# Queries and keys of an attention stage loaded in 768-byte pieces and laid in head order by VectorE and GpSimd

## What was changed

The DMAs of q and k take three neighbouring tokens of a head as one piece (768 bytes) into new buffers, qload and kload. VectorE (q) and GpSimd (k) copy each chunk from there into the order that TensorE turns, in a qraw and a kraw of one quad each. TensorE waits for these copies, and its turns write PSUM with a step of three. Eight slabs instead of ten fit before the end of attention, and they are loaded at other pairs; GpSimd splits the two halves of a slab behind two different pairs, and x's first block behind pairs 13 and 14 instead of 14. ScalarE's split of slab 4 moves back in the last period, and two register loads of VectorE move ahead of the experts' first low part.

```diff
-        NWA = 10
+        NWA = 8
-        qraw = alloc(att, "qraw", [P, 2, NCH, ROW, 2, D])
-        kraw = alloc(att, "kraw", [P, 2, NCH, ROW, 2, D])
+        qload = alloc(att, "qload", [P, 2, NCH, 2, ROW, D])
+        qraw = alloc(att, "qraw", [P, NCH, ROW, 2, D])
+        kload = alloc(att, "kload", [P, 2, NCH, 2, ROW, D])
+        kraw = alloc(att, "kraw", [P, NCH, ROW, 2, D])
-        LOAD_SLAB = (2, 4, 6, 8, 12, 12, 13, 13, 14, 14)
+        LOAD_SLAB = (3, 5, 7, 9, 12, 13, 14, 15)
-        def rows_of(x, g, s, h):
+        def token_rows(x, g, s, h):
             return bass.AP(tensor=x.tensor, offset=x.offset + (4 * g + 2 * s + h) * S * D,
-                           ap=[[D, D], [D * D, NCH * ROW], [1, D]])
+                           ap=[[ROW * D, D], [D * ROW * D, NCH], [1, ROW * D]])
-                wait(sp, turned, turned_no(g - 2, is_k, NCH - 1) if g >= 2 else 0)
+            def load_q(g):
+                wait(sp, q_laid, NCH * (g - 1))
+                for s in range(2):
+                    for h in range(2):
+                        sp.dma_start(qload[s * D:(s + 1) * D, g % 2, :, h, :, :].rearrange("p c r d -> p c (r d)"),
+                                     token_rows(q, g, s, h)).then_inc(raw_in[0][g % 2], 16)
...
                 if p:
                     load_windows(p)
-                if p // 2 + 2 < NQUAD:
-                    load_raw(p // 2 + 2, p % 2)
+                g = p // 2 + 2
+                if p % 2 == 0 and g < NQUAD:
+                    load_q(g)
                 if p + 1 < NPAIR:
                     load_pooled(p + 1)
+                if p % 2 == 0 and g < NQUAD:
+                    load_k(g)
...
+            def lay_k(g, c):
+                pool.wait_ge(raw_in[1][g % 2], 64 * (g // 2) + 64)
+                wait(pool, turned, turned_no(g - 1, 1, c) if g else 0)
+                pool.tensor_copy(kraw[:, c, :, :, :], kload[:, g % 2, c, :, :, :].rearrange("p h r d -> p r h d")
+                                 ).then_inc(k_laid, 1)
...
             def period(p):
                 normalise_local(p)
                 normalise_pooled(p)
+                lay_for(p + 1)
                 sum_v(p)
-                for j in slabs_lo(p):
-                    split_lo(j)
+                for which, done in ((0, w_lo_first), (1, w_lo)):
+                    for j in slabs_lo(p, which):
+                        pool.wait_ge(w_hi, j + 1)
+                        pool.tensor_tensor(w_part(j, which, 1), raw_part(j, which),
+                                           w_part(j, which, 0).bitcast(F32), ALU.subtract).then_inc(done, 1)
...
+                if p == SPLIT_X - 1:
+                    x_part_lo(0, range(NK // 2))
                 if p == SPLIT_X:
-                    x_part_lo(0)
+                    x_part_lo(0, range(NK // 2, NK))
...
             def last_period():
                 p = NPAIR - 1
-                split_hi(IN_ATT)
                 gate_exp(0, 0)
...
+                split_hi(IN_ATT)
+                gate_inverse(1, 1)
                 split_hi(IN_ATT + 1)
-                gate_inverse(1, 1)
...
+            def lay_q(g, c):
+                dve.wait_ge(raw_in[0][g % 2], 64 * (g // 2) + 64)
+                wait(dve, turned, turned_no(g - 1, 0, c) if g else 0)
+                dve.tensor_copy(qraw[:, c, :, :, :], qload[:, g % 2, c, :, :, :].rearrange("p h r d -> p r h d")
+                                ).then_inc(q_laid, 1)
...
                     add_up(p - 1, 2, LOC_BANK + 1, 0, GRP, GRP)
-
+                lay_for(p + 1)
...
+                pe.wait_ge((q_laid, k_laid)[is_k], NCH * g + c + 1)
                 raw = (qraw, kraw)[is_k]
-                if c == 0:
-                    pe.wait_ge(raw_in[is_k][g % 2], 64 * (g // 2) + 64)
-                out = bank(b, 2 * CH).rearrange("p (s r t) -> p s r t", s=2, r=ROW)
+                out = bank(b, 2 * CH).rearrange("p (s t r) -> p s t r", s=2, r=ROW)
                 for r in range(ROW):
-                    last = pe.transpose(out[:, :, r, :], raw[:, g % 2, c, r, :, :].rearrange("p h d -> p (h d)"), ident[:, :])
+                    last = pe.transpose(out[:, :, :, r], raw[:, c, r, :, :].rearrange("p h d -> p (h d)"), ident[:, :])
                 last.then_inc(turned, 1)
```

More of the change, by code:

```diff
@@ L248, in slabs_hi, with slabs_lo @@
             return [j for j in range(IN_ATT) if LOAD_SLAB[j] + 1 == p]
-        def slabs_lo(p):
-            return [j for j in range(IN_ATT) if LOAD_SLAB[j] + 2 == p]
+        def slabs_lo(p, which):
+            return [j for j in range(IN_ATT) if LOAD_SLAB[j] + 2 + which == p]
         SPLIT_X = 14
@@ L266, in build @@
         const_done = sem("const_done")
+        w_lo_first = sem("w_lo_first")
+        k_laid = sem("k_laid")
+        q_laid = sem("q_laid")
         cleared = sem("cleared")
@@ L406, in load_small, with load_k @@
                              ).then_inc(small_in, 16)
-            def load_raw(g, is_k):
-                raw, src = (kraw, k) if is_k else (qraw, q)
-                wait(sp, turned, turned_no(g - 2, is_k, NCH - 1) if g >= 2 else 0)
+            def load_q(g):
+                wait(sp, q_laid, NCH * (g - 1))
                 for s in range(2):
                     for h in range(2):
-                        sp.dma_start(raw[s * D:(s + 1) * D, g % 2, :, :, h, :].rearrange("p c r d -> p (c r) d"),
-                                     rows_of(src, g, s, h)).then_inc(raw_in[is_k][g % 2], 16)
+                        sp.dma_start(qload[s * D:(s + 1) * D, g % 2, :, h, :, :].rearrange("p c r d -> p c (r d)"),
+                                     token_rows(q, g, s, h)).then_inc(raw_in[0][g % 2], 16)
+            def load_k(g):
+                wait(sp, k_laid, NCH * (g - 1))
+                for s in range(2):
+                    for h in range(2):
+                        sp.dma_start(kload[s * D:(s + 1) * D, g % 2, :, h, :, :].rearrange("p c r d -> p c (r d)"),
+                                     token_rows(k, g, s, h)).then_inc(raw_in[1][g % 2], 16)
             def load_windows(p):
@@ L434, in load_slab @@
                 sp.dma_start(raw_part(j, 1), w_out[ds(j * P, P), :]).then_inc(s, 16)
-            load_raw(0, 0)
-            load_raw(0, 1)
-            load_raw(1, 0)
+            load_q(0)
+            load_k(0)
+            load_q(1)
             load_pooled(0)
             load_windows(0)
-            load_raw(1, 1)
+            load_k(1)
             for p in range(NPAIR):
@@ L538, in normalise_local @@
                         wait(pool, vsum, p)
-                        wait(pool, w_lo, sum(len(slabs_lo(n)) for n in range(p)))
-                        if p == SPLIT_X + 1:
-                            pool.wait_ge(x_lo, NK)
+                        pool.wait_ge(k_laid, NCH + sum(is_k for n in range(p + 1) for _, is_k, _ in turning(n)))
+                        wait(pool, w_lo_first, sum(len(slabs_lo(n, 0)) for n in range(p)))
+                        wait(pool, w_lo, sum(len(slabs_lo(n, 1)) for n in range(p)))
+                        wait(pool, x_lo, (p - SPLIT_X + 1) * (NK // 2))
                     pr = slice(e * 2 * SUB, (e + 1) * 2 * SUB)
@@ L559, in split_lo, with lay_for @@
                 last.then_inc(w_lo, 1)
+            def lay_k(g, c):
[3 more added lines that the diff above has]
+                                 ).then_inc(k_laid, 1)
+            def lay_for(p):
+                for g, is_k, c in turning(p):
+                    if is_k:
+                        lay_k(g, c)
             def period(p):
@@ L563, in period, with x_part_lo @@
                 normalise_pooled(p)
+                lay_for(p + 1)
                 sum_v(p)
-                for j in slabs_lo(p):
-                    split_lo(j)
-            def x_part_lo(i):
-                for kk in range(NK):
+                for which, done in ((0, w_lo_first), (1, w_lo)):
[3 more added lines that the diff above has]
+                                           w_part(j, which, 0).bitcast(F32), ALU.subtract).then_inc(done, 1)
+            def x_part_lo(i, parts=range(NK)):
+                for kk in parts:
                     pool.wait_ge(x_hi, i * NK + (kk + 1))
@@ L574, in _ @@
             pool.wait_ge(later_clear, 2)
+            for c in range(NCH):
+                lay_k(0, c)
+            lay_for(0)
             for p in range(NPAIR):
                 period(p)
+                if p == SPLIT_X - 1:
+                    x_part_lo(0, range(NK // 2))
                 if p == SPLIT_X:
-                    x_part_lo(0)
+                    x_part_lo(0, range(NK // 2, NK))
             for j in range(IN_ATT, NF):
@@ L897, in _, with lay_for @@
             dve.memset(ploc[:, :, LW:LW + 1], 1e-9)
+            def lay_q(g, c):
[3 more added lines that the diff above has]
+                                ).then_inc(q_laid, 1)
+            def lay_for(p):
+                for g, is_k, c in turning(p):
+                    if not is_k:
+                        lay_q(g, c)
```

(7 more changed lines are left out.)

## The program it belongs to

```python
def _attn_ref(q, k, v):                       # (4, 8, 576, 64)
    q_d, k_d, v_d = (t.reshape(B, H, S // 4, 4, D).mean(axis=3) for t in (q, k, v))
    out_up = np.repeat(softmax_attention(q_d, k_d, v_d), 4, axis=2)
    mask = np.abs(pos[:, None] - pos[None, :]) < 4
    out_local = softmax(np.where(mask, scale * q @ k.T, -1e9)) @ v
    return out_up + out_local
x = attn_out.transpose(0, 2, 1, 3).reshape(2304, 512)
h = x @ w_in                                  # 512 x 2048
x = (h * np.tanh(softplus(h))) @ w_out        # 2048 x 512
# then top-1 routing of 2304 tokens over 8 experts, 512 -> 1024 -> 512 each
```

## The kernel as it stood

| | |
|---|---|
| time, median of 3 runs (lowest to highest) | 858.07 us (857.1 to 860.08) |
| the profiled execution: its time, its span | 859.74 us, 857.9 us |
| busy: PE, DVE, ACT, POOL | 810.6, 450.0, 380.8, 192.6 us |
| moved by DMA | 51.43 MB |
| chain that ended last, whole span | PE 78%, SPq 11%, DVE 3%, DMA 3% |

### Profiler output for the unedited kernel

One profiled execution on the slowest core, in us unless ns is written; L12 is line 12 of the kernel. 1 busy time (PEld: TensorE's weight loads), 2 busy tenths in 40 slices (PEclk: granted clock), 3 DMA queues, 4 the chain that ended last, 5 costly groups with the idle time before them and its releaser, 6 DMA issues.

```text
span 857.9 us, 15745 instructions
## 1 busy us (share of the span) xinstructions
PE 810.6 (94%) x5243; PEld 705.8 (82%) x5244; DVE 450.0 (52%) x896; ACT 380.8 (44%) x754; POOL 192.6 (22%) x208
## 2 busy tenths in 40 slices
PE   5888998999999999999999999997999999999994
PEld 4777877899899899889989989986788888888883
DVE  6887685788565555555555556687731111111110
ACT  3565565676544544543454454561432222222221
POOL 2656576674100200010020020001211111111110
PEclk9899698999999999999999999997899999999998
DMA  9999999320000000000000002221521111111110
GB/s 145 157 175 151 163 153 202 85 79 1 37 1 1 1 37 0 0 37 0 0 37 0 0 0 85 67 84 38 197 73 49 37 49 37 47 37 42 44 37 15
DMA packets 87663, 51.43 MB, mean 60 GB/s; under 512 B 63936, under 2 KB 76736, under 8 KB 87616
## 3 DMA queue, kind: packets, MB, share of 16 engines
q1 hardware_dynamic: 84496, 40.87, 24.8%
q0 software_dynamic: 3120, 9.96, 3.5%
HBM read 41.38 MB, written 9.70 MB: 60 GB/s over the span
## 4 chain that ended last, share of the span: by engine, by line
PE 78%; SPq 11%; DVE 3%; DMA 3%; issue 2%; ACT 1%; POOL 0%; DVEq 0%; ACTq 0%; POOLq 0%
PE ps L1591 8%; PE ps L1473 8%; PE ps L1593 8%; PE ps L1592 8%; PE ps L1474 8%; PE ps L1475 8%; PE ps L1430 7%; PE ps L1435 7%; PE ps L1429 7%; SPq L414 5%; SPq L421 2%; PE ps L1614 2%; DMA vwin<-in_v_dram 2%; SPq L420 1%; PE ps L1490 1%
## 5 line engine op out<-in xcount | busy, mean ns | idle before, releaser
L753 ACT ACTIVATE Eb<-ps 128x384 f32<-128x384 f32 x96 | 47.0, 490 | 135.3 <-PE ps L1435 132.5
L1080 DVE TENSOR_SCALAR Tb<-Eb 128x384 f32<-128x384 f32 x96 | 43.0, 448 | 119.7 <-ACT Eb L753 119.7
L571 POOL TENSOR_TENSOR xl<-xT,xh 128x384 fp32r<-128x384 f32 x24 | 26.4, 1132 | 279.7 <-ACT xh L732 279.7
L1430 PE MATMUL ps<-xh,WA 128*128 128x384 f32 x240 | 81.5, 339 | 0.0
L1429 PE MATMUL ps<-xh,WA 128*128 128x384 f32 x240 | 81.0, 338 | 0.0
L1090 DVE TENSOR_TENSOR Eb<-Eb,Rb 128x384 f32<-128x384 f32 x96 | 57.8, 602 | 35.8 <-ACT Rb L760 35.5
L758 ACT ACTIVATE Rb<-Tb 128x384 f32<-128x384 f32 x96 | 50.5, 526 | 53.4 <-DVE Tb L1082 53.4
L1268 DVE TENSOR_TENSOR hTl<-ps,hTh 128x1024 fp32r<-128x1024 f32 x19 | 23.3, 1224 | 96.5 <-ACT hTh L839 96.5
L1473 PE MATMUL ps<-WA,gh 128*128 128x512 f32 x180 | 72.8, 404 | 0.5 <-DVE xT L986 0.5
L1475 PE MATMUL ps<-WA,gl 128*128 128x512 f32 x180 | 71.1, 395 | 0.0
L1474 PE MATMUL ps<-WA,gh 128*128 128x512 f32 x180 | 71.0, 394 | 0.0
(11 more groups left out here) (228 smaller groups left out, 1896.7 us busy)
## 6 DMA issues: line engine op xcount, KB each, us to landing
wsraw<-in_moe_w_dram SPq DMA_DIRECT2D x32, 256.0 KB, 3.2
qraw<-in_q_dram SPq DMA_DIRECT2D x32, 144.0 KB, 5.2
kraw<-in_k_dram SPq DMA_DIRECT2D x32, 144.0 KB, 5.5
vdraw<-in_v_dram SPq DMA_DIRECT2D x16, 288.0 KB
y_rows<-yrow SPq DMA_DIRECT2D x6, 768.0 KB, 3.6
vwin<-in_v_dram SPq DMA_DIRECT2D x32, 122.5 KB
Wraw<-in_moe_w_in_dram SPq DMA_DIRECT2D x10, 256.0 KB, 5.6
Wraw<-in_moe_w_out_dram SPq DMA_DIRECT2D x10, 256.0 KB, 7.3
```

What stands on the lines that cost most here:

```text
L1430: pe.matmul(dst, lo, xh[:, kk, :], start=False, stop=False)
```

## Timing with the edit

The edit saved 1.2% of the run time.

| | before | after |
|---|---|---|
| time, median (lowest to highest) | 859.08 us (857.1 to 860.64) | 848.13 us (844.81 to 850.19) |
| ratio after/before, 95% interval | | 0.9878 (0.9852 to 0.9904) |
| the profiled execution: its time, its span | 859.74 us, 857.9 us | 844.81 us, 843.0 us |

The kernel became faster by 8 to 13 us. The profiled execution of after is the fastest of its four (the other three took 848.08 to 850.19 us) and that of before lies in the upper half of its range. So the two traces differ by 14.9 us of span where the medians differ by 10.95 us, and a position read from one trace can lie some microseconds elsewhere in another execution.

What follows compares the result with a forecast made beforehand. The prediction took attention to be bound by DMA transfers in small packets, then by VectorE: 7 us less at its best rate, more if copies fill waits, taken as 12 us saved. It forecast 846 us, range 838 to 856.

Steps and rivals of the forecast that it cites:

- A transfer ends last before the change, and fewer packets end that: Attention to about 140 us: q/k packets fall from 36,864 to 12,288, a third less cost, so DMA falls behind TensorE and VectorE.
- The sum: Attention: 12 us saved in all, of which 7 us from VectorE at its best stretch's rate; later blocks unchanged.
- VectorE is the next limit: Attention, 20 to 140 us: 95.2 us of VectorE work with copies, at busy share 0.84, takes 113 us, 7 us less.
- The copies fall into VectorE's waits for scores: Attention: if VectorE's 24 copies, together 10.8 us, fill its waits for scores, more than 7 us is saved.
- GpSimd's copies fit beside its other work: Attention: GpSimd's 24 copies at 1.13 us each, 27 us, fit beside its 73.6 us of 120.
- The way to the other side: Attention: VectorE stays at 464 ns, taking 122 us instead of 120, and a late key stalls GpSimd: about 861 us; slower 0.10.
- The blocks after attention stay: After attention: these blocks are bound by TensorE and keep their time.

## Review

### Why the prediction was right

The main cause of the measured gain, 859.08 to 848.13 us, is the number of packets on the DMA engines during attention: with fewer of them, transfers that TensorE had to wait for came late less often. With the pieces alone put back to 256 bytes, and all else as changed, the kernel took 855.56 us, 0.9991 of before (0.9958 to 1.0024); with the slabs, the halves of x and the order of the splits at the end of attention alone as changed it took 857.51 us, 0.9994 of before (0.9974 to 1.0013). Neither differs from before by more than the runs resolve, while the whole change gives 0.9878 (0.9852 to 0.9904).

- **A transfer ends last before the change, and fewer packets end that.** Right. In the trace before, ScalarE waited 4.38 us for a weight slab and TensorE 2.75 us for a value window, at a DMA share of 1.11 from 20 to 140 us. After the change the share was 0.82, and the main queue took 167 us on each DMA engine instead of 213. Over all six traces it took 200 to 213 us with the small pieces and 167 to 175 us with the large ones. The Trainium skill, "DMA: Bandwidth & Descriptors", section "Specifications", gives 512 bytes as the least transfer for full rate; the trace agrees in direction: the same 51.43 MB took less engine time once 9.4 MB of them came in 768-byte instead of 256-byte pieces.
- **The sum.** 12 us were forecast, 10.95 us measured, and that this is so close is partly luck. Of the 12 us, 7 were VectorE's work at its best rate and 5 had no size of their own. It was summed as a smoother flow of work, but undisturbed pairs were as fast before (7.36 and 7.44 us) as after (7.56 us). In the trace before the loss was two gaps and what followed them: TensorE stood for 2.81 and 2.75 us, and then ran 114 matmuls in 13 us and 94 in 8 us at a granted clock of 0.53 and 0.58. At the pace after the change, 882 matmuls from 60 to 120 us or 14.7 a microsecond, these take 7.8 and 6.4 us. As an estimate that is 5.6 us of waiting and 6.8 us of slow clock, together 12.4 of the 13.5 us by which the feed-forward part starts earlier in the traces. The slow clock was no term of the prediction. The account is of the two traces, which lie 14.9 us apart; what the three slower executions of the kernel after lost, 3 to 5 us each, no trace shows.
- **VectorE is the next limit.** Half right, and its sizes were off. The copies took 540 to 545 ns, not 448, and VectorE kept 449 ns an instruction (55.68 us for 124 from 60 to 120 us), not 418. Against that it was busy 0.93 of this stretch, not 0.84, so its 226 instructions need 226 x 60 / 124 = 109 us where 113 were forecast; that the errors nearly cancel is luck. The pace of 7.56 us a pair does run through VectorE. But without its 24 copies a pair still takes 7.43 us and the kernel 847.35 us against 848.13: the chain through TensorE and ScalarE stands right behind.
- **The copies fall into VectorE's waits for scores.** Right, and it was for this that the prediction allowed more than 7 us. In the whole span VectorE waited 13.6 us for local scores before (first line) and 1.7 us after (second line); in the trace without the copies it is 10.6 us.

```profile
DVE lmax L942 <- PE ps L1329: 13.6, 14, 2.2
```

```profile
DVE lmax L987 <- PE ps L1377: 1.7, 2, 1.0
```

- **GpSimd's copies fit beside its other work.** Right, and they are smaller than sized: 502 ns each against 1.13 us. Without them the kernel took 848.84 us, no gain.
- **The way to the other side: a VectorE that stays slow, and a late key that stalls GpSimd.** VectorE did stay slow, 105.22 us for 233 instructions or 452 ns each from 20 to 140 us where 464 were feared, and the time fell all the same. The late key did not decide the change, but is real: with the small pieces put back a key 3.09 us late stalled GpSimd and kept TensorE waiting 3.31 us.
- **The blocks after attention stay.** Nearly. They stay but for the handoff from attention to the feed-forward part, from its first product to the first that needs the result, which is 1.3 us shorter; the kernel before with the slabs, the halves of x and the order of the splits alone as changed has this too, and it is too small for the times to show.

### What to carry to other kernels

Where DMA engines are full at a low rate, count the packets: joining neighbouring rows into one piece pays for an extra copy, if the copy falls into a wait of an engine that has one. A gap of TensorE costs more than its length when a stretch at half clock follows, as it did here behind gaps of about 3 us, so price a late transfer with that stretch. Look, too, how fast an undisturbed round already is: here it had nothing to gain, and all the gain was in the disturbed ones. And before taking work off the engine that now sets the pace, look how far behind the next chain is: here 0.13 us in 7.56.

### What the runs showed of the hardware

A gap of about 3 us on TensorE was followed by 13 and by 8 us at a granted clock of 0.53 and 0.58 in the kernel before, although TensorE was busy over 0.96 of both stretches. The slow stretch is not always that long: behind the gap of 3.31 us in the kernel with the small pieces put back, and behind the one of 2.54 us in the kernel without GpSimd's copies, about 4 us ran at 0.57 (122.90 to 126.90 us and 117 to 121 us of their traces). What decides its length these runs do not show. The same group of instructions shows the two levels in the kernel before (TensorE's timeline, eight turns, first at the low clock, then at the full clock):

```profile
88.35 1.92 PE L1361 MATMUL ps<-ident,pwin 128*70 128x128 f32 x8
...
131.21 1.07 PE L1361 MATMUL ps<-ident,pwin 128*70 128x128 f32 x8
```

The 1.3 us of the handoff go back to one instruction of VectorE, which lies on the chain of waits in the kernel before (VectorE, then GpSimd):

```profile
154.92 3.11 DVE L1080 TENSOR_SCALAR Tb<-Eb 128x384 f32<-128x384 f32 x1 [2.37 <-ACT Eb L753]
```

```profile
154.59 0.73 POOL L529 TENSOR_TENSOR vd<-vdraw 72x256 f32<-72x256 f32 x1
155.29 2.53 POOL L558 TENSOR_TENSOR WA<-Wraw,WA 128x512 fp32r<-128x512 f32 x2
```

and in the kernel after, where GpSimd has no slab to split at that moment (VectorE, then GpSimd):

```profile
141.43 0.61 DVE L1129 TENSOR_SCALAR Tb<-Eb 128x384 f32<-128x384 f32 x1 [2.37 <-ACT Eb L787]
```

```profile
141.09 0.73 POOL L542 TENSOR_TENSOR vd<-vdraw 72x256 f32<-72x256 f32 x1
```

It took 3.11 us before and ended 0.21 us after the last of three GpSimd instructions; after the change it took 0.61 us and ended 0.22 us after the only one that ran beside it. The Trainium skill, "SBUF — State Buffer", section "SBUF: two separate sides", has VectorE (in its two-port modes, or with two inputs in SBUF) and GpSimd share a pair of ports that one of them holds for a whole instruction while the other waits; the two ends agree with that, and before the wait lasted over several GpSimd instructions in a row. That the ports are the reason no run here isolates. VectorE's copies in the new layout were not drawn out in this way: all 24 took 540 to 545 ns.
